# Values of the first two query tiles in one group, and the first tile's scaling a step later

## The edit

Units 0 and 1 become one group of values, multiplied at step 4 in place of steps 3 and 4. Tile 0's outputs stand in columns 0 to 255 of `ps_o`, and tile 1's in columns 256 to 511. Both tiles are scaled at step 4, one after the other. The spreading of tile 0's weights stays at step 3, and the rounding of its outputs on ScalarE at step 4.

```diff
-VALUES = [(u,) if UNITS[u][0] < 2 else (u - 1, u) for u in range(MU) if u < 2 or u % 2]
+VALUES = [(u - 1, u) for u in range(1, MU, 2)]
...
+OUTPUTS_AT = {SPREAD_AT[1]: (0, 1)}
+OUTPUTS_AT.update({SPREAD_AT[_t]: (_t,) for _t in range(2, TQ)})
...
+        def outputs_at(t):
+
+            return E * HD if t == 1 else 0
...
             def m_values(b, g):
...
-                blocks = [(e, PTM[v % 3], i * UNITS[v][2]) for v in units for i, e in enumerate(UNITS[v][1])]
+                blocks = [(UNITS[v][0], e, PTM[v % 3], i * UNITS[v][2]) for v in units for i, e in enumerate(UNITS[v][1])]
                 for pair in range(0, len(blocks), 2):
-                    for k in range(t + 1):
-                        for e, p_t, first in blocks[pair:pair + 2]:
+                    n = blocks[pair][0]
+                    for k in range(n + 1):
+                        for _, e, p_t, first in blocks[pair:pair + 2]:
                             half = slice(e % 2 * HD, (e % 2 + 1) * HD)
-                            last = mm(ps_o[half, e // 2 * P:(e // 2 + 1) * P], VE[:, k, e * HD:(e + 1) * HD],
-                                      p_t[:, first + k * P:first + (k + 1) * P], k == 0, k == t)
+                            at_ = outputs_at(n) + e // 2 * P
+                            last = mm(ps_o[half, at_:at_ + P], VE[:, k, e * HD:(e + 1) * HD],
+                                      p_t[:, first + k * P:first + (k + 1) * P], k == 0, k == n)
                 last.then_inc(m_av, 1)
...
             def m_normalise(b, t):
...
-                dve.tensor_tensor(OX[:, t % 2, :], ps_o[:, 0:E * HD], SPREAD[:, t % 2, :], ALU.mult).then_inc(m_o, 1)
+                dve.tensor_tensor(OX[:, t % 2, :], ps_o[:, outputs_at(t):outputs_at(t) + E * HD], SPREAD[:, t % 2, :], ALU.mult).then_inc(m_o, 1)
...
-                    if k in SPREAD_AT:
-                        m_normalise(b, SPREAD_AT.index(k))
+                    for t in OUTPUTS_AT.get(k, ()):
+                        m_normalise(b, t)
```

## The program it belongs to

```python
for e in range(E):                      # E = 4, B = 2, S = 768, Hd = 64
    q, k, v = x @ wq[e], x @ wk[e], x @ wv[e]
    scores = scale * (q @ k.transpose(0, 2, 1))
    scores = np.where(causal, -1000000000.0, scores)
    a = np.exp(scores - scores.max(-1, keepdims=True))
    a /= a.sum(-1, keepdims=True) + 1e-09
    ye = a @ v @ wo[e]
    out += (gate weight of e for each token, 0 if e is not among its top 2) * ye
```

## Where the time went without the edit

| | |
|---|---|
| median of 3 runs | 434.73 us |
| profiled execution, its own time | 435.47 us |
| its span | 433.6 us |
| TensorE (PE) busy | 422.9 us, 98% |
| VectorE (DVE) busy | 289.4 us, 67% |
| ScalarE (ACT) busy | 226.7 us, 52% |
| GpSimd (POOL) busy | 144.7 us, 33% |
| granted TensorE clock, mean | 0.999 |

### Its profile

How to read it: one execution, slowest core, us unless ns; L and a number is a source line. 1 busy time by engine, 2 the same in 40 slices (tenths; PEclk the granted TensorE clock), 3 DMA queues, 4 the chain that set the end, 5 groups by cost and what they waited for, 6 DMA issues and landing times.

```text
span 433.6 us, 8330 instructions
## 1 busy us (share of the span) xinstructions
PE 422.9 (98%) x3218; PEld 362.3 (84%) x3218; DVE 289.4 (67%) x518; ACT 226.7 (52%) x581; POOL 144.7 (33%) x162
## 2 busy tenths in 40 slices
PE   8879999999999999999999999999999999999997
PEld 3659997887777899888877988898998899889985
DVE  5973569885497536877867875867665865565353
ACT  7986567864269746877846452444443323324120
POOL 5988936100237320002293575223112022200000
PEclk9999999999999999999999999999999999999999
DMA  8974380000790500000231013113212152301103
GB/s 275 343 245 138 88 313 2 2 1 2 258 344 6 168 2 1 2 2 0 70 114 62 2 48 98 48 50 97 57 43 95 72 200 68 99 0 50 48 2 145
DMA packets 14799, 39.66 MB, mean 91 GB/s; under 512 B 1656, under 2 KB 3368, under 8 KB 14760
## 3 DMA queue, kind: packets, MB, share of 16 engines
q1 hardware_dynamic: 14328, 38.60, 26.7%
q10 hardware_dynamic: 432, 0.52, 0.3%
HBM read 33.56 MB, written 4.72 MB: 88 GB/s over the span
## 4 chain that ended last, share of the span: by engine, by line
PE 88%; DMA 4%; ACT 4%; SPq 2%; issue 1%; DVE 0%; DVEq 0%; ACTq 0%
PE ps_s L781 30%; PE ps_o L781 19%; PE ps_x L781 16%; PE ps_t L781 11%; PE ps_t L969 4%; DMA VW<-in_vw 4%; ACT PA L1220 3%; PE ps_s L955 3%; PE ps_s L956 2%; PE ps_t L853 1%; PE ps_x L986 1%; ACT PTA L1254 1%; PE ps_s L1060 0%; PE ps_x L1060 0%; PE ps_o L1060 0%
## 5 line engine op out<-in xcount | busy, mean ns | idle before, releaser
L1472 ACT ACTIVATE HID_h<-HID_raw 128x384 fp32r<-128x384 f32 x48 | 25.1, 525 | 72.3 <-DVE HID_raw L1830 32.1
L724 POOL TENSOR_TENSOR W_raw<-W_raw 128x256 f32<-128x256 f32 x11 | 11.6, 1058 | 98.3 <-DMA W_raw<-in_ch 88.3
L781 PE MATMUL ps_s<-C_h,HID_l 128*128 128x512 f32 x96 | 37.8, 393 | 0.0
L781 PE MATMUL ps_s<-C_l,HID_h 128*128 128x512 f32 x96 | 37.7, 393 | 0.0
L781 PE MATMUL ps_s<-C_h,HID_h 128*128 128x512 f32 x96 | 37.7, 392 | 0.0
L1220 ACT ACTIVATE PA<-ps_s,nmaxA 128x120 f32<-128x120 f32 x96 | 34.1, 404 | 6.2 <-DVE nmaxA L1493 5.9
L1819 DVE SCALAR_TENSOR_TENSOR HID_l<-HID_raw,HID_h 128x384 fp32r<-128x384 f32 x48 | 27.9, 587 | 10.6 <-ACT HID_h L1472 8.3
L781 PE MATMUL ps_o<-V_h,W_h 128*128 128x384 f32 x96 | 32.8, 342 | 0.1
L1292 ACT ACTIVATE PM<-ps_s,nmaxM 128x128 f32<-128x128 f32 (+5 forms) x48 | 30.1, 633 | 4.9 <-DVE nmaxM L1586 4.5
L781 PE MATMUL ps_o<-V_h,W_l 128*128 128x384 f32 x96 | 32.4, 337 | 0.0
L781 PE MATMUL ps_o<-V_l,W_h 128*128 128x384 f32 x96 | 32.3, 337 | 0.0
(11 more groups left out here) (255 smaller groups left out, 1238.3 us busy)
## 6 DMA issues: line engine op xcount, KB each, us to landing
VW<-in_vw SPq DMA_DIRECT2D x12, 512.0 KB, 7.7
W_raw<-in_ch SPq DMA_DIRECT2D x12, 512.0 KB, 3.5
C_raw<-in_ch SPq DMA_DIRECT2D x12, 512.0 KB, 3.8
VT<-in_vT SPq DMA_DIRECT2D x8, 384.0 KB, 7.5
out_x<-US SPq DMA_DIRECT2D x11, 256.0 KB, 3.6
QT<-in_qT SPq DMA_DIRECT2D x7, 384.0 KB, 6.2
KP<-in_kT SPq DMA_DIRECT2D x6, 384.0 KB, 6.8
raw<-in_tok SPq DMA_DIRECT2D x4, 384.0 KB, 3.1
```

Of the source, the lines that this page charges most:

```text
L781: return pe.matmul(out, lhsT, rhs, start=start, stop=stop)
L1472: act.activation(*own(s, n, half), ACT.Relu).then_inc(g_hi, 1)
```

## On the chip

Change in run time: +0.39%.

The changed kernel took 436.13 us (median of 21 runs, 434.86 to 438.55), the kernel before beside it 434.67 us (21 runs, 433.56 to 436.3). The ratio is 1.0039, with a 95% interval of 1.0024 to 1.0053: slower by 1.0 to 2.3 us. The forecast was 435.8 us.

The account below looks back on a forecast made before the run. TensorE was taken to bound most of the kernel (busy 98%), with the limit passing back and forth at steps 3 to 6. Delays of 0.45 to 0.65 us in two batches, about 1.1 us, gave 435.8 us (range 434.6 to 436.4).

Parts of the forecast that it names:

- the saving ahead of the wait: Step 3: eight value products (0.66 us) leave, but unit 2's transposes still wait for VectorE's copy of unit 1; saved: nothing.
- The 0.44 us that the larger group adds: Step 4, behind the fixed wait: twenty-four products take 1.53 us where sixteen took 1.09 us, adding 0.44 us.
- The delay through VectorE: Step 4: two scalings make VectorE's next maxima and copy of unit 3, which releases transposes, slip by about 0.65 us.
- the larger of the two delays: TensorE's 0.44 us or VectorE's 0.65 us: the larger counts, 0.45 to 0.65 us in each of two batches.
- ScalarE's exponentials slip by 1.6 us: Step 4: ScalarE's rounding of tile 0's outputs waits until about 74.8 us, so two exponentials behind it slip 1.6 us.
- nothing is given back: Final stages of the kernel: full of TensorE work, they give back nothing of the delay.
- The counter-case: Merging saves 0.22 us busy time a batch and the first wait shrinks: about 434.1 us; faster by over 0.2% had 0.07.
- the first wait: Ahead of unit 2's transposes, 0.36 us idle, set by VectorE's copy of unit 1; taken as fixed, shrinking only in the counter-case.

Follow-up runs that it names:

- the second set of runs: The changed kernel run once more with no edit, against the kernel before: ratio 1.0023 (0.9996 to 1.0049), median 436.17 us.
- two copies moved: Kernel before, with VectorE's copy of unit 1 ahead of step 3's weight operations and unit 0's ahead of step 2's maxima of unit 2: ratio 0.9999.

## Review

### Why the prediction was right

**The main cause.** The merge moved eight of TensorE's products, of step 3, from ahead of a wait with slack to behind it. That makes 0.43 us of the loss in each batch; another 0.12 us comes from the first tile's scaling, which the merge moves too. The same eight products, computed once more, cost 0.01 to 0.03 us a batch ahead of that wait and 0.43 to 0.45 us behind it. The changed kernel lost 0.56 and 0.54 us in its two batches, 1.10 us in all, and its measured ratio is 1.0039 (1.0024 to 1.0053).

**That the saving ahead of the wait is worth nothing** was right. The next scores started 0.68 us sooner, and the transposes of the third unit's probabilities, which come next, when they had before; TensorE's idle time in front of them went from 0.36 to 1.05 us. What they waited for is VectorE's copy of the second unit's transposed probabilities: with that copy alone moved ahead of three small operations, the original kernel got faster by 0.49 and 0.40 us in its batches (433.94 us, ratio 0.9968, 0.9947 to 0.9989), and the changed one by 0.82 and 0.67 us.

**The 0.44 us that the larger group adds**, taken from 1.53 us for 24 products and 1.09 us for 16, measured 0.43 us: the scores behind it start that much later.

**The delay through VectorE**, from two scalings ahead of its next maxima and copy, was put at about 0.65 us, with the 0.44 us already in it, and the larger of the two delays was to count. The larger one did count, but it measured 0.55 us at that copy and at the transposes behind it. It is a sum of 0.43 us for TensorE's larger group and 0.12 us because two scalings and a remainder now stand ahead of the next maxima. With the late scaling alone, and the products where they were, the kernel lost 0.11 and 0.12 us a batch. The forecast had this term 0.1 us too large, and its range of 0.45 to 0.65 us a batch held what was measured.

**That ScalarE's exponentials slip by 1.6 us** was right (1.58 us in the trace), but I left open what that costs. It costs nothing: with the rounding of tile 0's outputs moved behind them they ran 1.9 us earlier, and the kernel lost 0.56 and 0.55 us all the same.

**That nothing is given back** was right: from the first MoE's end to the second's start it is 72.34 us in the original and 72.33 and 72.38 us in two profiles of the changed kernel, and from the second's end to the end of the kernel 221.5 us in the original and 221.4 us in both.

**The counter-case** was a kernel of about 434.1 us: the merge saves a turnover, estimated at 0.22 us of busy time a batch, and the first wait shrinks as well. The busy time inside the two batches fell by 0.13 and 0.17 us, and the wait did not shrink by itself. With the copy moved ahead by hand the changed kernel took 434.25 us, but the original with the same move was still 0.23 and 0.27 us a batch ahead in the trace. The copy and tile 1's weights on VectorE still held TensorE up, so that the merge kept only 0.32 us of what it saved ahead of them, against 0.44 us for the larger group and 0.12 us for the late scaling.

**What stays open.** The median is 1.5 us above the kernel before, and the ratio's centre stands for 1.7 us, where the traces give 1.1 us. Both intervals hold 1.1 us (the second set of runs gave 1.0023, 0.9996 to 1.0049), and no stretch of either trace outside the MoE shows a loss that repeats. The granted clock does not account for the rest either: in the second set, the executions with a mean clock of 0.999 or 1.000 have a median of 435.86 us (9 of them) against 434.49 us (26 of the kernel before), 1.4 us apart. So I hold the rest for scatter, without having shown it. One form of the change was not tried: to scale tile 0 while tile 1's products are being written into the other half of the same bank. The Trainium skill (PSUM — Partial Sum Buffer, section PSUM bank collisions raise a hardware error) says that two engines must not be in one bank and the same partitions at once, and that the hardware does not arbitrate; no run here shows it. In this layout the late scaling therefore comes with the merge.

### What to carry to other kernels

Before you count what a merge of TensorE work saves, find the next wait behind it that another engine sets, and ask on which side of it the work lands: saved ahead of a wait is nothing, as here, and so is work added there while it fits the slack (0.43 us in a wait of 0.52 us); added behind it, it was paid in full. To price a place in the schedule, double the work that stands there. When a wait ends on an engine that works through a list in order, look at what stands ahead of the releasing operation in the list, and at what stands behind it that TensorE will want next: one reordering here gained 0.4 to 0.5 us a batch, and a second one lost it again.

### What the runs showed of the hardware

- A wait costs TensorE more than its idle column says: 0.36 us idle, but 0.52 us between starts, with and without it. With the copy first, the weight load ahead of the transposes starts at 69.84, together with the last score product; before, it starts at 71.62, and that product at 70.89.
- The releaser that the profile names can be a bystander. It named ScalarE's exponentials for the wait of 1.05 us; moving VectorE's copy alone took 1.02 us out of the way from the mask product to those transposes (2.31 to 1.29 us).
- Ahead of the first MoE the executions differ, and only in part with the clock. The granted clock was 0.97 on average over the first 58 us of the first profile of the changed kernel, whose MoE began at 59.48, and 1.00 in the second, where it began at 57.77. With two copies moved it was 0.94, and the MoE began at 62.25. But in the nine profiles with 1.00 it began anywhere from 57.54 to 59.00 us, a spread of 1.5 us that no run here explains. None of these kernels differs from another there. That spread is larger than the 1.1 us under study, and a stretch between two fixed instructions of the trace leaves it out: its length agreed between two profiles of the changed kernel to 0.02 us.
